# Moving one store to another queue and reordering VectorE's small jobs between two routing searches

### What is the reference?

```python
def _moe_ref(x, w_in, w_out, alpha):
    h = x @ w_in
    g = np.maximum(h, 0.0) + alpha * np.minimum(h, 0.0)
    return (g @ w_out).astype(np.float32)

def _moe2_ref(x, w_gate, w1, w2):
    N, D = x.shape
    E = w_gate.shape[1]
    cap = N // E
    logits = x @ w_gate
    order = np.argsort(-logits.flatten())
    assigned = -np.ones(N, dtype=np.int64)
    counts = np.zeros(E, dtype=np.int64)
    for idx in order:
        tok, e = (int(idx) // E, int(idx) % E)
        if assigned[tok] >= 0 or counts[e] >= cap:
            continue
        assigned[tok] = e
        counts[e] += 1
        ...
    out = np.zeros((N, D), dtype=np.float32)
    for e in range(E):
        mask = assigned == e
        h = np.maximum(x[mask] @ w1[e], 0.0)
        out[mask] = h @ w2[e]
    return out.astype(np.float32)
```

### What was edited?

Six edits, all at or just behind the handover:

- the very last row store is issued by ScalarE's own queue, right after the copy that fills its tile, and no longer by SyncE's, which goes on to the weights of the first expert;
- in round 0, VectorE computes the row numbers (`indices`) before `front_best` (two operations on the logits), not after;
- in `body(0)` the first digit stands ahead of the turns of the rows (place 2, was 4), the second digit at place 16 (was 6), and the later counts and digits, the offsets and the inverse two to five places later; the idle matmuls at place 4 go from 3 to 1;
- round 1: all three `rows_lo(0, ..)` stand ahead of the wait for the second count; `relu_lo(0, 0)` to `relu_lo(0, 6)` stand one search step (or one phase) sooner;
- round 2: `rows_lo(1, 0)` stands behind the first digit, `rows_lo(1, 1)` ahead of the wait for the second count and `rows_lo(1, 2)` behind the second hits; `relu_lo(0, 6)` has gone to the end of round 1;
- in `body(1)` the counts, digits, offsets and inverse stand one place later.

```diff
@@ -435,7 +435,7 @@
                 if b == 0:
                     load_next_heads(NCH - 1, 1)
             for c in range(NCH - 2, NCH):
-                for b in range(B):
+                for b in range(B if c < LAST else B - 1):
                     store(c, b)
 
             def load_expert(p):
@@ -741,6 +741,8 @@
                     nc.scalar.copy(lgT[:, cols], banks[5][:, cols]).then_inc(lgT_ready, 1)
                 for b in range(B):
                     out_rows(LAST, b)
+                act.wait_ge(x2n_ready, NT + OUT_PRE)
+                act.dma_start(x2rows[bass.ds((NT - 1) * P, P)], x2n[:, (B - 1) % 2]).then_inc(x2_stored[(B - 1) % 2], 16)
 
             act.sem_inc(x2n_ready, OUT_PRE)
             def first_keys(b):
@@ -1251,13 +1253,12 @@
                 if p == 1 and m == 2:
                     rows_lo(0, 0)
                     rows_lo(0, 1)
-                if p == 1 and m == 4:
-                    relu_lo(0, 0)
+                    rows_lo(0, 2)
+                if p == 1 and 3 <= m <= 5:
+                    relu_lo(0, m - 3)
                 if p == 2 and m == 2:
-                    relu_lo(0, 6)
-                    rows_lo(1, 0)
+                    rows_lo(1, 1)
                 if p == 2 and m == 3:
-                    rows_lo(1, 2)
                     relu_lo(0, 7)
                 if p == 2 and m == 6:
                     relu_lo(1, 1)
@@ -1275,14 +1276,12 @@
 
             def while_placing(p, m):
 
-                if p == 1 and m == 2:
-                    rows_lo(0, 2)
                 if p == 2 and m == 4:
                     relu_lo(1, 0)
                 if p >= 2 and m == 2:
-                    rows_lo(p - 1, 1)
-                if p == 1 and m >= 5:
-                    relu_lo(0, m - 4)
+                    rows_lo(p - 1, 1 if p > 2 else 2)
+                if p == 1 and m == 6:
+                    relu_lo(0, 3)
 
             def search(p, level, k):
 
@@ -1305,6 +1304,8 @@
                     while_placing(p, level * V3 + n + 1)
                     dve.wait_ge(digit_ready, m)
                     hold(V.tensor_reduce(found[level], full_at[level], AX_X, ALU.max))
+                    if (p, level, n) == (2, 0, 0):
+                        rows_lo(1, 0)
 
             def close(p):
 
@@ -1317,8 +1318,8 @@
                 V.tensor_tensor_scan(running[:], ones[:, 0:2 * NT], sure_tie, 0.0, ALU.mult, ALU.add).then_inc(running_ready, 1)
                 hold(V.tensor_scalar(closing, full, fullmax, CLOSED, ALU.is_equal, ALU.mult))
                 hold(V.tensor_tensor(logits[:], logits[:], over_tokens(closing, E), ALU.add))
-                if p >= 2:
-                    relu_lo(p - 1, 2)
+                if p >= 1:
+                    relu_lo(p - 1, 4 if p == 1 else 2)
 
             def slots(p):
 
@@ -1349,19 +1350,16 @@
                 close(p)
                 slots(p)
                 inversion(p)
-                if p in (1, 2):
-                    relu_lo(p - 1, 3)
+                if p == 2:
+                    relu_lo(1, 3)
                 inversion_b(p)
                 if p >= 3:
                     relu_lo(p - 1, 3)
+                dve.wait_ge(inverse_ready, 3 * p + 2)
+                indices(p)
                 if p == 1:
-                    relu_lo(0, 4)
-                dve.wait_ge(inverse_ready, 3 * p + 2)
-                if p == 0:
-                    front_best(slice(0, NT))
-                indices(p)
-                if p >= 1:
-                    front_best(slice(0, NT))
+                    relu_lo(0, 5)
+                front_best(slice(0, NT))
                 front_rank(slice(0, NT))
                 if p >= 2:
                     relu_lo(p - 1, 4)
@@ -1371,7 +1369,7 @@
                 if p + 2 < E:
                     start_key(slice(0, NT))
                 if p == 1:
-                    relu_lo(0, 5)
+                    relu_lo(0, 6)
 
             front(slice(KNOWN, NT))
             front_keys(slice(KNOWN, NT), onehot_ready)
@@ -1778,12 +1776,12 @@
             def body(new):
 
                 q = new + 1
-                counts_at = ((2, 5, 18, 23, 27, 31), (7, 11, 15, 19, 23, 27), (3, 7, 12, 17, 21, 25))[new] if new < 3 else (2, 7, 11, 16, 21, 25)
-                digits_at = ((4, 6, 19, 24, 28, 32), (9, 13, 16, 20, 24, 28), (5, 10, 14, 18, 22, 26))[new] if new < 3 else (4, 9, 13, 17, 22, 26)
-                offsets_at = (36, 32)[new] if new < 2 else 30
-                inverse_at = (45, 41)[new] if new < 2 else 39 if new < E - 2 else 26
+                counts_at = ((2, 5, 21, 26, 30, 34), (8, 12, 16, 20, 24, 28), (3, 7, 12, 17, 21, 25))[new] if new < 3 else (2, 7, 11, 16, 21, 25)
+                digits_at = ((2, 16, 23, 28, 32, 36), (10, 14, 17, 21, 25, 29), (5, 10, 14, 18, 22, 26))[new] if new < 3 else (4, 9, 13, 17, 22, 26)
+                offsets_at = (40, 33)[new] if new < 2 else 30
+                inverse_at = (47, 42)[new] if new < 2 else 39 if new < E - 2 else 26
                 turns_at = ((2, 4, 4), (9, 11, 13), (7, 9, 11))[new] if new < 3 else (5, 7, 10)
-                busy_at = {2: 1, 4: 3, 5: 1, 6: 1} if new == 0 else {}
+                busy_at = {2: 1, 4: 1, 5: 1, 6: 1} if new == 0 else {}
                 for at in range(6 * NF2):
                     if q < E - 1:
                         for m in range(2 * V3):
```

### Where does the old version spend its time?

One profiled execution on the slowest core, in us unless ns is written; L12 is line 12 of the kernel. 1 busy time (PEld: TensorE's weight loads), 2 busy tenths in 40 slices (PEclk: granted clock), 3 DMA queues, 4 the chain that ended last, 5 costly groups with the idle time before them and its releaser, 6 DMA issues.

```text
span 796.7 us, 15969 instructions
## 1 busy us (share of the span) xinstructions
PE 771.1 (97%) x6317; PEld 649.0 (81%) x6317; DVE 501.5 (63%) x1047; ACT 220.1 (28%) x453; POOL 473.1 (59%) x469
## 2 busy tenths in 40 slices
PE   6899999999999999999999999998999999999996
PEld 4578888888888888888888788765987989989996
DVE  8887766555656666666654334477887878876221
ACT  1333322111211111112111211203244354353451
POOL 6899985555555555554654322406666775775971
PEclk8999999999999999999999999999999999999998
DMA  8875522212122222222103000015523605417501
GB/s 212 227 205 155 152 77 71 64 60 68 55 66 70 71 64 70 65 64 69 31 11 150 30 31 1 0 40 189 190 80 140 211 13 216 162 57 264 173 15 46
DMA packets 47081, 78.32 MB, mean 98 GB/s; under 512 B 6304, under 2 KB 32032, under 8 KB 46624
## 3 DMA queue, kind: packets, MB, share of 16 engines
q1 hardware_dynamic: 38352, 59.42, 23.2%
q10 hardware_dynamic: 5584, 8.46, 3.8%
q0 software_dynamic: 3072, 9.44, 3.4%
HBM read 67.85 MB, written 9.44 MB: 97 GB/s over the span
## 4 chain that ended last, share of the span: by engine, by line
PE 84%; DVE 10%; issue 2%; DMA 1%; POOL 1%; ACT 1%; POOLq 0%; SPq 0%; DVEq 0%; ACTq 0%
PE bank L1410 24%; PE bank L1412 22%; PE bank L1411 22%; PE bank L1427 3%; PE bank L1461 3%; PE bank L1444 2%; PE bank L1520 2%; PE bank L1677 2%; PE bank L1575 2%; DVE grid L1296 1%; PE bank L1736 1%; DVE both L929 1%; PE bank L1480 1%; POOL gl L539 1%; DMA xg<-x2rows,idx 1%
## 5 line engine op out<-in xcount | busy, mean ns | idle before, releaser
L539 POOL TENSOR_TENSOR gl<-g,gh 128x512 fp32r<-128x512 f32 x80 | 107.5, 1344 | 158.5 <-ACT gh L717 158.5
L1072 DVE TENSOR_SCALAR q<-bank,alpha_sb 128x512 f32<-128x512 f32 x96 | 71.9, 749 | 141.6 <-PE bank L1412 141.4
L717 ACT CAST gh<-g 128x512 fp32r<-128x512 f32 x80 | 49.7, 621 | 284.8 <-PE bank L1412 251.1
L1410 PE MATMUL bank<-xTh,win_h 128*128 128x512 f32 x288 | 113.4, 394 | 0.3 <-DVE xTl L965 0.3
L1412 PE MATMUL bank<-xTh,win_l 128*128 128x512 f32 x288 | 112.3, 390 | 0.0
L1411 PE MATMUL bank<-xTl,win_h 128*128 128x512 f32 x288 | 112.2, 390 | 0.0
L1410 PE MATMUL bank<-gh,wout_h 128*128 128x512 f32 x240 | 99.6, 415 | 1.1 <-DVE vs L956 0.5
L1412 PE MATMUL bank<-gh,wout_l 128*128 128x512 f32 x240 | 94.1, 392 | 0.0
L1411 PE MATMUL bank<-gl,wout_h 128*128 128x512 f32 x240 | 93.8, 391 | 0.0
L641 POOL TENSOR_TENSOR w1l<-raw,w1h 128x384 fp32r<-128x384 f32 x64 | 64.6, 1010 | 35.2 <-ACT w2h L798 35.1
L1410 PE MATMUL bank<-xeh,w1h 128*128 128x384 f32 x192 | 69.7, 363 | 0.0
(11 more groups left out here) (239 smaller groups left out, 1584.8 us busy)
## 6 DMA issues: line engine op xcount, KB each, us to landing
raw<-w SPq DMA_DIRECT2D x32, 768.0 KB, 8.4
rt<-rT SPq DMA_DIRECT2D x48, 96.0 KB, 2.8
vs<-v SPq DMA_DIRECT2D x48, 96.0 KB, 2.9
vn<-v SPq DMA_DIRECT2D x24, 192.0 KB, 2.9
x2rows<-x2n SPq DMA_DIRECT2D x24, 192.0 KB, 1.9
kt<-kT SPq DMA_DIRECT2D x44, 96.0 KB, 2.4
kn<-kN SPq DMA_DIRECT2D x20, 192.0 KB, 2.4
rn<-rN SPq DMA_DIRECT2D x20, 192.0 KB, 2.7
```

The source lines that it names most:

```text
L539: nc.gpsimd.tensor_tensor(gl[:, f % 2], g[:, f % 2], gh[:, f % 2].bitcast(F32), ALU.subtract).then_inc(gl_ready, 1)
L717: nc.scalar.copy(gh[:, f % 2], g[:, f % 2]).then_inc(gh_ready, 1)
L1072: nc.vector.tensor_scalar(q[:, f % 2], h, 0.0, alpha_sb[:, f:f + 1], ALU.min, ALU.mult).then_inc(q_ready, 1)
L1410: nc.tensor.matmul(o, a_h, b_h, start=first, stop=False)
```

### How fast was the old version?

| | before |
|---|---|
| median of 3 runs | 796.79 us (796.51 to 797.76) |
| span of the profiled execution | 796.7 us |
| TensorE matmul busy | 771.1 us (97%) |
| VectorE busy | 501.5 us (63%) |
| ScalarE busy | 220.1 us (28%) |
| GpSimd busy | 473.1 us (59%) |
| chain that ended last | TensorE 84%, VectorE 10%, issue 2%, DMA 1% |
| TensorE busy in 530 to 540 us, 540 to 550 us | 8.74 us, 8.09 us |
| DMA share in 540 to 550 us | 0.68 |

### What did the forecast say?

TensorE was taken as fed by a chain across engines from the handover on, nearly full afterwards; 1.4 - 0.6 + 0.8 + 0.5 = 2.1 us off 796.8 gave 794.7 us, range 792.6 to 796.6 us.

### Did it help?

The kernel now needs 0.67% more time.

| | before | after |
|---|---|---|
| median | 797.17 us (796.51 to 797.76, 5 runs) | 802.52 us (802.21 to 803.13, 5 runs) |
| ratio, after to before | | 1.0067, 95% interval 1.0056 to 1.0077 |
| span of the profiled execution | 796.7 us | 801.0 us |
| TensorE matmul busy | 771.1 us | 769.4 us |
| TensorE busy in 560 to 590 us | 28.83 us | 25.14 us |

The change made the kernel slower by 5.35 us. The work is the same but for two idle matmuls; TensorE stands still more.

A forecast was written before the change was run, and what follows sets the result against it.

The forecast's parts named there:

- counts set further apart should save most of the 0.58 us before a count and another like it: 0.8 us.: Behind the handover, on TensorE: later places for the counts remove short waits before them, a gain of 0.8 us.
- All on the path, since the rest of the kernel only moves forward: Whole kernel: the full sum of 2.1 us shortens the run, because everything behind the start only comes sooner.
- I take 1.4 us for the start of the products: At the handover: earlier grid, unbroken low parts and sooner weights load let the first product start sooner, gaining 1.4 us.
- Minus 0.6 us: Around 547 us: products that start sooner run their first microsecond at TensorE's half clock, giving back 0.6 us.
- For the second expert: 0.5 us: At the turns of the second expert's rows, which wait 0.56 us for a low part: it comes sooner, gaining 0.5 us.
- The way to be slower: Half clock reaches first products (1.5 us), second gather lands late (1.5 us), start gains 1 us: 798.8 us; slower, chance 0.09.

The follow-up runs named there:

- the handover's part alone: Kernel before with last store on ScalarE's queue, indices ahead of front_best, first digit ahead of turns, two idle matmuls less, rows_lo(0, 2) before second count: 797.33 us.

### Why was the prediction wrong?

- **The main cause.** 794.7 us was forecast and 802.52 us measured (797.17 before). Two moves that do not fit together cost more than the handover won. The first is the later places of round 1's counts, digits, offsets and inverse in TensorE's order. On the kernel with the handover's part alone (797.33 us) they took the time to 803.09 us, 5.8 us more, with no low part of a product moved. They stand up to four groups of products later in the stream (a group is three matmuls), while VectorE makes the low parts of these same products at fixed steps of the search: left where they were, the low parts come too late, and TensorE's products wait for them (1.71, 0.91, 1.52, 0.59 us). The second is the low parts moved sooner, as the change does. For the hidden tiles 0 to 3 (counted from 0) that helps: with those sooner and tiles 4 to 6 left where they were, all else as changed, the kernel took 799.44 us. For tiles 4 to 6 it goes too far: they stand ahead of their input, VectorE waits for ScalarE (1.55, 1.07 and 0.59 us), with the routing behind it, and then TensorE for the routing, 1.42 and 0.56 us at the inverse and 1.35 us at the first count of round 2. Measured in the traces from the close of round 0, the changed kernel ends 6.12 us later than the one with the handover alone (267.55 against 261.43 us). Of this 3.56 us go when the low parts of tiles 4 to 6 are put back, an estimated 1.5 us of them the half clock that followed the gap at the inverse; 2.56 us stay with the later places and the rest.
- **The step that failed: "counts set further apart should save most of the 0.58 us before a count and another like it: 0.8 us."** The wait before a count was read as TensorE's count coming too early. It was one wait in a loop, from grid to count to hits to digit and back to the grid. The 0.58 us before the fourth count did go, and so did 0.45 us before a digit. But between the later counts stand the same four groups of products as before; what moved is the digit, from one group behind its count to two. It comes 1.45 us behind the count instead of 0.94, the next grid starts that much later, three counts now wait 0.35 to 0.38 us for it, and a step takes 3.16 us instead of 2.72. By the last count of round 1 the lead of 1.65 us at the first product was lost (26.48 us after the close of round 0, 26.12 before). The close of round 1 came 1.76 us later than before (29.80 against 28.04; 26.88 with the handover alone), and most of that is the next step: VectorE waited 1.32 us at the low part of tile 3, which now stands ahead of the last digit.
- **The sooner low parts were not weighed at all.** The forecast took a low part moved one step ahead as harmless or good. VectorE runs its jobs in the order written, so a job ahead of its input holds up all behind it. The worst is the low part of the sixth hidden tile (`relu_lo(0, 5)`) ahead of the next round's first operation: its high part stands in ScalarE's order behind two casts of the next expert's weights, which ScalarE could start only when their load had landed, at 571.28 us. In the changed kernel the tile's product itself ended no sooner than these casts (572.13 us), held up by the inverse, and the wait was 1.07 us. With the low part of tile 4 back alone the product ended at 570.33 us, the casts alone held the high part until 572.94 us, VectorE waited 3.09 us, and the kernel took 803.7 us, no gain. With 5 and 6 back it took 800.71 us, with all three 799.44 us, 3.1 us less than the change took (3.8 us less when both are set against the runs of before beside them).
- **"All on the path, since the rest of the kernel only moves forward" failed.** The start did move forward, but the stretch from there to the first expert's output took 42.61 us instead of 36.38 (57.06 - 14.45 and 52.48 - 16.10 us after the close of round 0). The stream of products was limited by the routing of the next expert, which had become longer.
- **"I take 1.4 us for the start of the products" was about right.** 1.65 us came in the changed kernel, with the load of the weights out 1.55 us sooner (about 1 us was forecast). The handover's part alone ended 1.15 us sooner in the trace; by the times it is 797.33 against 797.84 us, a ratio of 0.9994 (0.9984 to 1.0003), too small a gain for these times to show.
- **"Minus 0.6 us" for the half clock did not come there:** 547 to 548 us ran at 1.00. It came later, unforeseen: behind the gap at the inverse TensorE ran at 0.50 from 571 to 574 us, an estimated 1.5 us of loss.
- **"For the second expert: 0.5 us" had the wrong sign.** The waits at the turns of its rows did shrink, from 0.56 to 0.32 us, but from the output of the first expert to that of the second the changed kernel took 32.99 us and the one before 32.64 (the first copies at 590.51 and 623.50 us, 586.60 and 619.24 us). This 0.35 us belongs to round 2's part: all five kernels with it took 32.99 to 33.02 us there, all three without it 32.64 or 32.65. How it divides among that part's edits is open.
- **The way to be slower was half seen.** A later inverse was in it, with a gather landing late behind its weights; but the gather was not waited for, and the inverse put two places sooner made it worse (805.43 us), because it was the low part ahead of it on VectorE that set its time.

What stays open: of the 2.1 us (2.56 in the traces) by which the kernel with the low parts of tiles 4 to 6 put back is above the handover alone, 0.37 us lies behind expert 0's output, in round 2. The rest lies with the close of round 1, which came 2.94 us later: 1.53 us at the last count, by the slower pace, and 1.4 us behind it, by tile 3's low part. Neither was run apart. Nor was the other half of the pair: the low parts sooner with the places in TensorE's order as before. So it is not shown what they cost without the later places.

### What carries over to other kernels?

When two engines share a loop (a search step) beside a stream of products, the place of each small job is fixed from two sides: after its input is there, before its reader needs it. Moving one engine's part to later places shifts that window for every job of the other, and the moved jobs must be checked for what stands in front of their input on the third engine too (here a cast that waits for a load). Price a change at such a loop by the length of the whole round, not by one wait in it: here a digit one group of products further behind its count made each step 0.44 us longer, though as many products stood between the counts as before. And when one wait has been removed without gain, look for the next one in series before taking it for harmless.

### What was not expected of the hardware?

The same gap on TensorE was once followed by half the clock and once not. In the changed kernel the waits of 1.42 and 0.56 us of TensorE at the inverse (0.58 us of work in 568 to 570 us) were followed by a granted clock of 0.50 from 571 to 574 us, products 0.32 us apart instead of 0.17; in the kernel with the low parts of tiles 5 and 6 put back the same two waits, at nearly the same times (569.69 and 570.55 us against 569.79 and 570.65), were followed by 1.00 throughout, with products 0.17 us apart. Ten products at 0.32 us instead of 0.17 us are 1.5 us (an estimate from the spacing), and the forecast for the second kernel, which had counted on that loss, was 1.2 us too high. The Trainium skill ("TensorE: Matmul & The Clock Gate", Part 1: The HAM clock gate) says that the gate watches activity on a schedule of its own that does not start with the kernel, so that the transition varies; these two traces agree, as far as two executions can. Nor did the length of a gap alone tell: behind one of 1.71 us, in the kernel with the handover and the later places, the clock stayed at 1.00 (0.29 us of work in 553 to 555 us), and behind one of 3.51 us, in the kernel with the low part of tile 4 put back, it was 0.50 from 580 to 582 us. A cost or gain from the clock behind such a gap is therefore a chance, not a term of a sum.
